# Value loads of the lead moved from SyncE to ScalarE

## The diff under test

SyncE no longer issues the lead's values. ScalarE issues those of pairs 0 to 3 at its start, ahead of `gate` and the zeroing of the pads, and those of pair n+4 at the top of iteration n. What each load waits for is the same as before.

```diff
@@ SyncE
-            def load_led_values(n):
-
-                wait(sp, pv_ready, n - 2 * HP + 1)
-                columns = VC if n >= SP_PAIRS else VC // 2
-                sp.dma_start(led_values(n)[:, 0:columns], v_in[n, :, 0:columns]
-                             ).then_inc(led_v_loaded[place(n)], 16)
-
...
             for n in range(HP):
                 load_led(n)
-            for n in range(2, HP):
-                load_led_values(n)
             cover = windows_cover(sp)
             with sp.If(cover):
                 for n in range(HP, LED + 1):
                     load_led(n)
-                    load_led_values(n)
                     if n > LED - HP:
                         load_weights(0, 0, n - (LED - HP) - 1)
@@ ScalarE
-            for n in range(2):
-                act.dma_start(led_values(n)[:, 0:VC // 2], v_in[n, :, 0:VC // 2]).then_inc(led_v_loaded[n], 16)
+            def load_led_values(n):
+
+                wait(act, pv_ready, n - 2 * HP + 1)
+                columns = VC if n >= SP_PAIRS else VC // 2
+                act.dma_start(led_values(n)[:, 0:columns], v_in[n, :, 0:columns]
+                              ).then_inc(led_v_loaded[place(n)], 16)
+
+            for n in range(HP):
+                load_led_values(n)
             act.dma_start(gate[:, 0:2], sb_in).then_inc(gate_loaded, 16)
...
                 for n in range(LED + 1):
+                    if n + HP <= LED:
+                        load_led_values(n + HP)
                     if n % HP == 0 and n > HP:
                         split_xt_hi(n // HP - 2, ps_h[:, 1])
                     if n >= 2:
```

## What the kernel has to compute

```python
x = attention(q, k, v)            # B 2, heads 8, S 768, D 64; keys: the first n_global,
                                  # and the n_local before each query; bias -slope * distance
h = np.maximum(x @ w_in, 0.0)
x = (s * (h * h) + b) @ w_out     # first layer
h = np.maximum(x @ w2_in, 0.0)
out = (h * h) @ w2_out            # second layer
```

## The kernel as it stood

| | us |
|---|---|
| median of 3 runs | 637.08 |
| the profiled execution | 638.44 |
| its span | 636.6 |
| TensorE matmul busy | 624.9 (98%) |
| VectorE busy | 306.8 (48%) |
| ScalarE busy | 313.4 (49%) |
| GpSimd busy | 308.5 (48%) |
| share of the 16 DMA engines on SyncE's queue | 22.3% of the span |

### One profiled run, no edit

The page is one execution under the profiler, slowest core; times in us unless marked ns, Lnnn a source line. Parts: engine busy times, 40 slices in busy tenths (PEclk is TensorE's granted clock), DMA queues, the critical chain, the costliest instruction groups (busy, mean ns, idle before and its releaser), DMA issues.

```text
span 636.6 us, 10333 instructions
## 1 busy us (share of the span) xinstructions
PE 624.9 (98%) x3085; PEld 523.5 (82%) x3085; DVE 306.8 (48%) x745; ACT 313.4 (49%) x566; POOL 308.5 (48%) x255
## 2 busy tenths in 40 slices
PE   8979999999999999999999999999999999999997
PEld 6878888888888888887888888888888888888886
DVE  7647766556787655654333343333232233333332
ACT  7645555555655555555444454444454444444443
POOL 6425555555375555534444444444444444444442
PEclk9979999999999999999999999999999999999999
DMA  6994444222222222002222210000010000100001
GB/s 157 256 259 144 134 135 140 81 76 66 67 67 68 75 75 59 0 34 78 91 97 99 100 37 0 1 0 0 1 67 0 1 0 0 66 0 0 0 0 66
DMA packets 20035, 41.38 MB, mean 65 GB/s; under 512 B 3040, under 2 KB 9312, under 8 KB 20000
## 3 DMA queue, kind: packets, MB, share of 16 engines
q1 hardware_dynamic: 19280, 40.75, 22.3%
q10 hardware_dynamic: 720, 0.20, 0.2%
HBM read 37.80 MB, written 3.15 MB: 64 GB/s over the span
## 4 chain that ended last, share of the span: by engine, by line
PE 95%; DMA 2%; DVE 1%; issue 0%; ACT 0%; SPq 0%; POOL 0%; DVEq 0%; POOLq 0%
PE ps_y L542 14%; PE ps_h L509 14%; PE ps_y L536 14%; PE ps_y L534 14%; PE ps_h L514 13%; PE ps_h L519 13%; PE ps_b L483 4%; PE ps_b L467 2%; DMA qk_raw<-qk_in 2%; PE ps_s L458 1%; PE ps_s L456 1%; PE ps_y L483 1%; PE ps_y L549 1%; PE ps_h L494 1%; PE ps_h L581 1%
## 5 line engine op out<-in xcount | busy, mean ns | idle before, releaser
L1214 POOL TENSOR_TENSOR wout_lo<-w_raw,wout_hi 128x512 fp32r<-128x512 f32 x96 | 125.0, 1302 | 194.6 <-ACT wout_hi L824 194.6
L1119 DVE TENSOR_SCALAR g_hi<-square,gate 128x512 fp32r<-128x512 f32 x96 | 69.2, 721 | 281.0 <-ACT square L858 281.0
L534 PE MATMUL ps_y<-g_hi,wout_hi 128*128 128x512 f32 x384 | 150.2, 391 | 0.0
L536 PE MATMUL ps_y<-g_hi,wout_lo 128*128 128x512 f32 x384 | 149.6, 390 | 0.0
L1208 POOL TENSOR_TENSOR win_lo<-w_raw,win_hi 128x512 fp32r<-128x512 f32 x96 | 125.3, 1305 | 16.0 <-ACT win_hi L736 11.4
L852 ACT ACTIVATE relu<-ps_h 128x512 f32<-128x512 f32 x96 | 57.5, 599 | 118.3 <-PE ps_h L519 117.0
L824 ACT CAST wout_hi<-w_raw 128x512 fp32r (+1 forms) x96 | 59.7, 622 | 109.4 <-PE ps_y L542 106.6
L542 PE MATMUL ps_y<-g_lo,wout_hi 128*128 128x512 f32 x384 | 106.4, 398 | 0.9 <-DVE g_lo L1126 0.9
L509 PE MATMUL ps_h<-x_hi,win_hi 128*128 128x512 f32 (+1 forms) x380 | 104.9, 398 | 0.0
L514 PE MATMUL ps_h<-x_lo,win_hi 128*128 128x512 f32 (+1 forms) x380 | 102.0, 390 | 0.0
L519 PE MATMUL ps_h<-x_hi,win_lo 128*128 128x512 f32 (+1 forms) x380 | 101.9, 390 | 0.0
(11 more groups left out here) (108 smaller groups left out, 490.7 us busy)
## 6 DMA issues: line engine op xcount, KB each, us to landing
w_raw<-w_in SPq DMA_DIRECT2D x32, 512.0 KB, 3.7
qk_raw<-qk_in SPq DMA_DIRECT2D x67, 192.0 KB, 3.3
values<-v_in SPq DMA_DIRECT2D x40, 132.0 KB, 2.1
out<-tables SPq DMA_DIRECT2D x8, 256.0 KB, 2.5
out<-work SPq DMA_DIRECT2D x4, 256.0 KB, 2.1
w_raw<-qk_in SPq DMA_DIRECT2D x4, 192.0 KB, 7.2
qk_raw<-qk_in SPq DMA_DIRECT2D x4, 128.0 KB, 3.6
w_raw<-qk_in SPq DMA_DIRECT2D x4, 128.0 KB, 2.7
```

What stands on the lines that cost most here:

```text
L534: nc.tensor.matmul(ps_y[:, k, 0:n], wout_hi[:, j % 2, k * P:(k + 1) * P], g, start=bank_read is not None, stop=False)
L536: nc.tensor.matmul(ps_y[:, k, 0:n], wout_lo[:, j % 2, k * P:(k + 1) * P], g, start=False, stop=False)
L1119: nc.vector.tensor_scalar(g_hi[:, j % 2, 0:size], squares, s_gate, b_gate, ALU.mult, ALU.add).then_inc(g_hi_done, 1)
L1214: nc.gpsimd.tensor_tensor(wout_lo[:, j % 2], raw[:, CT:], wout_hi[:, j % 2], ALU.subtract).then_inc(wout_lo_done, 1)
```

## Expected

TensorE was taken to bound the kernel except in the lead, where pair 17's load does. ScalarE +3.8, stall -3.6 and clock -2.5 gave -2.3 us, with some lost to small waits: 635.2 us, range 631.5 to 640.0.

## On the chip

Change in run time: -0.64%.

| | before | after |
|---|---|---|
| median, us | 637.08 | 633.18 (632.19 to 633.27, 5 runs) |
| the profiled execution, us | 638.44 | 632.34 |
| its span, us | 636.6 | 630.5 |
| its granted clock | 0.995 | 0.999 |
| TensorE matmul busy, us | 624.9 | 621.5 |

The ratio is 0.9936, 95% interval 0.9918 to 0.9954: 3.9 us faster by the medians, with both ends of the interval on the fast side. The profiled pair differs by more, 6.1 us, because the execution of before that was profiled is one of its longer ones and that of after one of its two shorter ones. One execution of before that took 3590.73 us is left out of the ratio as disturbed.

The account below looks back on a forecast made before the run.

Parts of the forecast that it names:

- That one load bounds the lead, and that a stall and a clock fall of some 6 us hang on it: In the lead, pair 17's queries and keys land late: VectorE stalls 3.6 us, then TensorE's clock at 0.50 costs about 2.5.
- Pair 17 lands at about 36 us, 1.6 us earlier: SyncE's queue: loads issued three to five us earlier fill only idle DMA time, so pair 17 lands at about 36 us.
- ScalarE's issues cost 3.8 us before pair 17: ScalarE in the lead: added issues at its start and in early iterations make computation reach pair 17 about 3.8 us late.
- The stall of 3.6 us goes, and is spent on ScalarE: At pair 17 in the lead: VectorE's 3.6 us wait vanishes, but ScalarE's delay of about 3.8 us uses it up.
- The clock gives back 2.5 us: TensorE after the wait for pair 17: without the long stop its clock stays at 1.00, saving 2.5 us.
- The sum: Whole kernel: +3.8 for ScalarE, -3.6 for the stall, -2.5 for the clock, together -2.3 us, some lost to small waits.
- The way to the other side, a clock fall early on from ScalarE's delay: TensorE's early work or 40 us: gaps drop the clock to 0.50, about 639.5 us; slower by over 0.3% had chance 0.24.

## Afterwards

### Why the prediction was right

The forecast was 635.2 us, in a range of 631.5 to 640.0 that held both signs; measured were 633.18 us. The direction and the term of the clock were right, the price of ScalarE's issues was not.

The main cause of the 3.9 us: in the kernel before, SyncE issued the values of the lead in between, 0.58 us apiece and back to back with all else, and waited for their places. So the first 2 MB of weights (four loads of 512 KB) went out 4 to 5 us later than they could, the DMA engines stood for part of 10 to 15 us (busy 0.78 of it, 1.05 after the change), and the keys of pair 17, last in the queue behind those weights, landed at 37.6 us instead of 34.2 (at 36.2 and 36.5 us in two more executions of the same loads). VectorE, TensorE behind it, and then TensorE's clock paid for it: of the 3.9 us, 2.9 are the clock's. With 13 useless 1 KB loads issued by SyncE where the values had been, the changed kernel took 637.55 us; with only the old waits put back, 638.79 us. With all values on SyncE but three pairs later, and those of pairs 15 and 16 behind pair 17, it took 632.74 us, so ScalarE and its queue are not what helps.

- **That one load bounds the lead, and that a stall and a clock fall of some 6 us hang on it:** right. The profiled pair differs by 6.1 us. By medians it is less, since the profiled execution of before had a slow DMA stream (253 GB/s from 15 us to the landing; two other executions of the same loads had 268 and 264, landed pair 17 at 36.2 and 36.5 us and stalled for 2.2 and 2.6 us).
- **Pair 17 lands at about 36 us, 1.6 us earlier:** right in kind, too small: 34.2 us, 3.4 us earlier. I counted only idle time of the DMA engines, 2.4 us or less. That part is borne out, 0.3 MB more by 15 us, or 1.3 us. The rest is 0.23 MB less moved by the landing (7.74 against 7.97 MB; not the values, which had all arrived) and a rate of 267 against 253 GB/s, in part the luck of the profiled execution. Against the other two executions of the same loads the landing came 2.0 and 2.3 us earlier, not far from the 1.6 forecast. I had also said that weights and pair 17 go out earlier, and both did; it is the weights that count. With pair 17 alone issued at 25.9 us, later than before, the kernel took 633.05 us.
- **ScalarE's issues cost 3.8 us before pair 17:** this step failed. I took 0.5 to 0.7 us for each, from the issues at the start, and laid them end to end on the critical path. In the iterations one took 0.33 us and ran beside the exponentials, two of which took 0.70 us with an issue among them and 0.69 without. Only the two additional issues at the start cost time: ScalarE began 1.13 us later, and the delay did not grow over the next eight issues. The scores of pair 8 began at 16.66 us instead of 15.52, 1.14 us late; those of pair 16 at 33.76 us instead of 33.60, only 0.16 us late. In between stands a wait that I had not looked at: VectorE waits in iteration 11 for the bias tables that GpSimd makes (2.0 us before, 1.1 us after), and these come at 23.6 us before and 23.7 us after. It took up the delay.
- **The stall of 3.6 us goes, and is spent on ScalarE:** half right. The stall went, and only 0.16 us of it was spent there.
- **The clock gives back 2.5 us:** right, 2.9 us. With the data as late as ever but TensorE kept at work through the stall, 637.19 us became 634.28.
- **The sum:** my -2.3 us was the clock alone, with stall and ScalarE cancelling. Measured are -3.9 us: 2.9 us of clock and, by the difference of medians (634.28 to 633.18 us, from two comparisons), about 1.1 us for the rest, the stall above all. That the total came out as near as this is in part luck: I set a stall of 3.6 us against a delay of 3.8, and the runs show a stall of 2.2 to 3.6 us against a delay of 0.16. The part of the stall is smaller than the 3.4 us of the traces would give for two reasons: other executions of before stall for less, and ScalarE's late start gives some back. It leaves TensorE with 0.36 of 2 us of work between 8 and 10 us, in some executions the clock falls behind that, and the first regular round begins 1.0 us later (44.96 us in a kernel whose lead is the same up to there, against 43.97 us). The two runs of after at a clock of 0.999 took 632.2 and 632.3 us, 2.0 us less than the 634.28 us.
- **The way to the other side, a clock fall early on from ScalarE's delay:** it exists, as just said, but costs 1 us and not all of the gain, because GpSimd's tables take up ScalarE's own delay before pair 17. Where the early landing did not make up for it (the old waits left in SyncE's order) the kernel was 0.33% slower than before.

The Trainium skill, page "DMA: Bandwidth & Descriptors", section "Issuing engines are not separate DMA queues", says that starting DMAs from several engines "will only save the time on the sequencer it takes to initiate the DMA, which is usually small relative to the DMA itself". The first half is what the runs show: the second queue brought nothing, the issue time did. The second half holds here for a single issue, 0.58 us beside the several us from the issue of a pair's values to their landing; but up to 13 such times in one order stood ahead of the loads that mattered.

What stays open: how much of the 1.1 us left beside the clock is bytes and how much is engines filled sooner was not separated; nor was why fewer loads behind pair 17 had been moved when it landed. Two executions of the kernel with the values issued three pairs later took 1.6 us longer than its other two, although their clock was 1.000 (1.000 and 0.999 in the others), for which I have no reason.

### What to carry to other kernels

When a load is late, look at what its issuing engine did before: an issue costs the same for 1 KB as for 132 KB, so many small loads ahead of the large ones can leave the DMA engines idle although nothing seems to wait. Before moving issues to another engine, try the order on the same engine: put loads whose places come free late, and that are needed late, behind those that could already run. And price a stall of TensorE with the clock behind it: here the clock was the larger part.

### What the runs showed of the hardware

- An issue on SyncE took 0.58 us for 132 KB and 0.58 us for 1 KB in a row of issues; after a wait, one took 0.33 us (23.15 us in the kernel before). On ScalarE it took 0.39 to 0.61 us at the start and 0.33 us in the iterations, beside ScalarE's own exponentials, which it did not delay (0.70 us for two, 0.69 without).
- The same gap in TensorE's work (0.36 to 0.39 of 2 us busy) was followed by a full clock in one execution and by 0.66 over the next 5 us in another, of kernels that are the same up to there. Executions of one kernel can therefore have times in steps: before, where another gap lies behind the late load, took 633.9 to 634.0, 635.5 to 636.0 or 636.8 to 638.9 us, by the clock it was granted.
- Fourteen products added in the lead were followed by a stop of 2.3 us for issue some 320 us later; with ten, and ten unused instructions taken out elsewhere, there was none. A kernel with added instructions needs its whole trace looked at before its time is read.
- The same loads filled the DMA engines at 253 GB/s in one execution and at 264 and 268 in two others, and the landing moved by 1.1 and 1.4 us.
